# Order of splits and products around the second layer's rows, the MLP's end and its first product

## The diff under test

- Rows: for experts 0 to 2, ScalarE makes the high part of row 2 before the next expert's first pair_highs, and those of rows 3 and 4 before the second pair_highs.
- The last two down products of the MLP (steps 46 and 47) run before round 0 instead of between its products. The copies of the last tile, its T and B forms and their splits are put in another order on ScalarE, VectorE and GpSimd, the waits of round 2 are set part by part, and the low parts of T2 and T1 alone are made on VectorE, those of T3 and T4 on GpSimd.
- The first up product multiplies by the high halves of x first (8 passes) and waits for the low halves only before its last 4; before it, three products of 512 columns whose result is not used run on TensorE. VectorE makes the low halves of x for units 0 and 1 in another order against the sums.

```diff
@@ -88,6 +88,8 @@
 
 PAIR_HIGH_IN, W2_HIGH_IN = (2, 4), (3, 5, 6, 7)
 
+PAIR_HIGH_BEHIND = (2, 4)
+
 
 def later_units(n):
 
@@ -658,10 +660,19 @@
                 chunk, fb = up_chunk(n)
                 i = chunk % SLOTS
                 h = banks[:, 4 + n % 2, 0:XB * blocks[1]].rearrange("p (b t) -> p b t", t=XB)
-                for k in range(KB):
-                    passes = split_passes(w_hi[i], w_lo[i], x_blocks(HI, k, blocks), x_blocks(LO, k, blocks))
-                    for j, (a, m) in enumerate(passes):
-                        mm = e.matmul(h, a[:, fb, P * k:P * (k + 1)], m, start=(k == 0 and j == 0), stop=(k == KB - 1 and j == 2))
+                if n == 0:
+
+                    for k in range(KB):
+                        for j, a in enumerate((w_hi[i], w_lo[i])):
+                            e.matmul(h, a[:, fb, P * k:P * (k + 1)], x_blocks(HI, k, blocks), start=(k == 0 and j == 0), stop=False)
+                    e.wait_ge(x_lo, MLP_TILES[0][1])
+                    for k in range(KB):
+                        mm = e.matmul(h, w_hi[i][:, fb, P * k:P * (k + 1)], x_blocks(LO, k, blocks), start=False, stop=(k == KB - 1))
+                else:
+                    for k in range(KB):
+                        passes = split_passes(w_hi[i], w_lo[i], x_blocks(HI, k, blocks), x_blocks(LO, k, blocks))
+                        for j, (a, m) in enumerate(passes):
+                            mm = e.matmul(h, a[:, fb, P * k:P * (k + 1)], m, start=(k == 0 and j == 0), stop=(k == KB - 1 and j == 2))
                 mm.then_inc(h_done, 1)
 
             def mlp_down(n):
@@ -712,7 +723,7 @@
                 elif u == 1:
                     e.wait_ge(x2_act, 5)
                 elif u == 2:
-                    e.wait_ge(b_low, 9)
+                    e.wait_ge(b_low, 7)
 
                 if u >= 2:
                     e.wait_ge(c11_made, u - 1)
@@ -721,7 +732,7 @@
                 if u == 1:
                     e.wait_ge(x2_act, 6)
                 elif u == 2:
-                    e.wait_ge(t_low_dve, 4)
+                    e.wait_ge(t_low_dve, 1)
                 if u >= 2:
                     e.wait_ge(u3_made, u - 1)
                 seventh(u, S2, (t_form, T2), 1)
@@ -734,14 +745,22 @@
                 if u % ROUNDS == 0 and u:
 
                     e.wait_ge(acc_done, ROWS * (u // ROUNDS))
+                if u == 2:
+                    e.wait_ge(t_low_dve, 2)
                 seventh(u, S1, (t_form, T1), 2)
                 e.wait_ge(m1_copied, u + 1)
+                if u == 2:
+                    e.wait_ge(b_low, 8)
                 seventh(u, A12, (b_form, B21), 0, start=False)
 
             def products_7_3_4(u):
                 e.wait_ge(u2_made, u + 1)
+                if u == 2:
+                    e.wait_ge(t_low, 10)
                 seventh(u, S3, (t_form, T3), 1, start=False)
                 e.wait_ge(m5_copied, u + 1)
+                if u == 2:
+                    e.wait_ge(b_low, 9)
                 seventh(u, S4, (b_form, B22), 2, start=False)
                 if u == 1:
                     e.wait_ge(x2_dve, 6)
@@ -795,12 +814,17 @@
             values(1)
             pooled_values(1)
 
+            for i in range(3):
+                e.matmul(banks[:, 5, :], ident, work0["a_loc"][:, 0:512], start=True, stop=True)
+
 
             for n in range(MLP_STEPS):
                 tile, f = divmod(n, F_BLOCKS)
                 if tile == 0:
                     wait_split(up_chunk(n))
-                if f == 0:
+                if n == 0:
+                    e.wait_ge(x_hi, MLP_TILES[0][1])
+                elif f == 0:
                     e.wait_ge(x_lo, sum(MLP_TILES[tile]))
                 if n >= 2:
                     e.wait_ge(g_done, n - 1)
@@ -832,14 +856,12 @@
                         values(unit)
                         pooled_values(unit)
 
-
-            products_1_6(0)
             mlp_down(MLP_STEPS - 2)
-            products_5_2(0)
             mlp_down(MLP_STEPS - 1)
-            products_7_3_4(0)
+
+
             for expert in range(EXPERTS):
-                for u in range(max(ROUNDS * expert, 1), ROUNDS * (expert + 1)):
+                for u in range(ROUNDS * expert, ROUNDS * (expert + 1)):
                     products_1_6(u)
                     products_5_2(u)
                     products_7_3_4(u)
@@ -1056,14 +1078,14 @@
                         pair_highs(t)
 
 
+            copy_tile(TILES - 1)
             copy_m1(0)
+            t_highs(TILES - 1, 0, 2)
             copy_m5(0)
+            t_highs(TILES - 1, 2, 2)
             make_c11(0)
-            copy_tile(TILES - 1)
             b_highs(TILES - 1)
-            t_highs(TILES - 1, 0, 2)
             copy_m1(1)
-            t_highs(TILES - 1, 2, 2)
             copy_m5(1)
             make_c11(1)
             for expert in range(EXPERTS):
@@ -1080,11 +1102,10 @@
                         pair_highs(PAIRS * expert + 2 + PAIR_HIGH_IN.index(idx))
                     if idx in W2_HIGH_IN:
                         w2_highs(expert, 2 * W2_HIGH_IN.index(idx))
-                for q in range(ROWS):
-                    if q < 2 and expert + 1 < EXPERTS:
-                        pair_highs(PAIRS * (expert + 1) + q)
-                    if q + 2 < ROWS:
-                        expert_high(expert, q + 2)
+                for q in range(2, ROWS):
+                    expert_high(expert, q)
+                    if q in PAIR_HIGH_BEHIND and expert + 1 < EXPERTS:
+                        pair_highs(PAIRS * (expert + 1) + PAIR_HIGH_BEHIND.index(q))
 
         @block.vector
         def vector_program(e):
@@ -1136,6 +1157,10 @@
                 if unit >= 2:
                     e.wait_ge(pooled_turned, 1 if unit == 2 else unit)
                 e.tensor_tensor(work_of(unit)["a_pool"][:, :, :], s_pool(unit), bcast_last(m, POOLED), ALU.mult).then_inc(pooled_normed, 1)
+
+            def x_low(b):
+                e.wait_ge(x_hi, b + 1)
+                e.tensor_tensor(x[:, b, LO], x_full[:, b, LO], x[:, b, HI].bitcast(F32), ALU.subtract).then_inc(x_lo, 1)
 
             def sum_up(unit):
                 e.wait_ge(local_out, unit + 1)
@@ -1153,11 +1178,6 @@
                         dst = x_full[:, b, LO, :, WIN * r:WIN * (r + 1)].rearrange("p h (s t) -> p h s t", t=FACTOR)
                         src = out_view(unit)[:, r, pair * HP:(pair + 1) * HP, :].rearrange("p h (s t) -> p h s t", t=FACTOR)
                         e.tensor_tensor(dst, src, bcast_last(up, FACTOR), ALU.add).then_inc(x_summed, 1)
-                for pair in range(WINS // 2):
-                    b = UNIT // XB * unit + pair
-                    e.wait_ge(x_hi, b + 1)
-                    e.tensor_tensor(x[:, b, LO], x_full[:, b, LO], x[:, b, HI].bitcast(F32), ALU.subtract).then_inc(x_lo, 1)
-
             def split_low(block):
                 c, fb = block
                 i = c % SLOTS
@@ -1170,29 +1190,35 @@
                 for d in range(2, KB):
                     e.tensor_copy(x2[tile][:, d, :], banks[:, d, 0:TILE]).then_inc(x2_dve, 1)
 
-            def make_t(tile):
...
+            def t_low(tile, form):
                 e.wait_ge(t_made, 4 * tile + 4)
-                for i, form in enumerate((T2, T1, T3, T4)):
-                    e.wait_ge(t_high, 4 * tile + max(i, 2) + 1)
-                    e.tensor_tensor(of_tile(t_form, form, LO, tile), of_tile(t_full, form, LO, tile),
-                                    of_tile(t_form, form, HI, tile).bitcast(F32), ALU.subtract).then_inc(t_low_dve, 1)
+                e.wait_ge(t_high, 4 * tile + 3)
+                e.tensor_tensor(of_tile(t_form, form, LO, tile), of_tile(t_full, form, LO, tile),
+                                of_tile(t_form, form, HI, tile).bitcast(F32), ALU.subtract).then_inc(t_low_dve, 1)
 
             def normalise_probs():
                 e.wait_ge(ld_probs, 16)
@@ -1296,7 +1322,11 @@
             normalise(1)
             pooled_normalise(1)
             sum_up(0)
+            x_low(0)
             sum_up(1)
+            x_low(1)
+            x_low(2)
+            x_low(3)
 
             for n in range(MLP_STEPS):
                 tile, f = divmod(n, F_BLOCKS)
@@ -1308,6 +1338,8 @@
                 for unit, stage in later_units(n):
                     if stage == LAST_STAGE:
                         sum_up(unit)
+                        x_low(2 * unit)
+                        x_low(2 * unit + 1)
                 for unit, stage in later_units(n):
                     if stage == 2:
                         maxima(unit)
@@ -1319,16 +1351,24 @@
 
                 for t in range(TILES - 1):
                     if n == T_FORMS_AT[t]:
-                        make_t(t)
+                        make_t1(t)
+                        make_t3(t)
+                        make_t2(t)
+                        make_t4(t)
                 if n == PROBS_AT:
                     normalise_probs()
 
+
+            copy_tile(TILES - 1)
+            make_t1(TILES - 1)
```

(45 more changed lines are left out.)

## The program it belongs to

```python
x = (out_up + out_local)            # attention, 1152 tokens x 512
h = np.maximum(x @ w_in, 0.0)       # 512 x 2048
x = (s * h * h + b) @ w_out         # 2048 x 512
p = probs / (probs.sum(-1, keepdims=True) + 1e-09)
for e in range(4):
    h = np.maximum(x @ w1[e], 0.0)  # 512 x 1024
    out += p[:, e:e + 1] * (h @ w2[e])   # 1024 x 512
```

## Baseline

| | before |
|---|---|
| median of 3 runs | 658.61 us (657.27 to 660.45) |
| the profiled execution | 660.36 us, span 658.5 us |
| TensorE matmul (PE) busy | 627.0 us (95%) |
| weight loads (PEld) busy | 579.6 us (88%) |
| VectorE (DVE) busy | 298.5 us (45%) |
| GpSimd (POOL) busy | 240.2 us (36%) |
| ScalarE (ACT) busy | 236.3 us (36%) |

### Profiler output for the unedited kernel

One profiled execution on the slowest core, in us unless ns is written; L12 is line 12 of the kernel. 1 busy time (PEld: TensorE's weight loads), 2 busy tenths in 40 slices (PEclk: granted clock), 3 DMA queues, 4 the chain that ended last, 5 costly groups with the idle time before them and its releaser, 6 DMA issues.

```text
span 658.5 us, 11275 instructions
## 1 busy us (share of the span) xinstructions
PE 627.0 (95%) x4748; PEld 579.6 (88%) x4748; DVE 298.5 (45%) x479; ACT 236.3 (36%) x443; POOL 240.2 (36%) x208
## 2 busy tenths in 40 slices
PE   4799999999999999899799999799999799999997
PEld 3699999999999999898588999588999588999886
DVE  6465663534336334745432444522455522356332
ACT  4765553333334434444210344310343311244110
POOL 4575460010005345577400385600286600185000
PEclk9799999999999999999899999999999989999999
DMA  9685310100000013100000310100420100410111
GB/s 294 251 296 161 84 46 8 42 29 1 2 0 1 33 43 150 33 33 3 30 1 20 144 61 2 33 0 1 161 65 1 32 1 0 160 33 1 48 49 48
DMA packets 9206, 39.53 MB, mean 60 GB/s; under 512 B 1196, under 2 KB 1324, under 8 KB 7604
## 3 DMA queue, kind: packets, MB, share of 16 engines
q1 hardware_dynamic: 9012, 38.70, 17.5%
q10 hardware_dynamic: 144, 0.12, 0.1%
HBM read 36.45 MB, written 2.36 MB: 59 GB/s over the span
## 4 chain that ended last, share of the span: by engine, by line
PE 82%; DVE 5%; POOL 5%; ACT 3%; DMA 2%; issue 2%; SPq 0%; POOLq 0%; DVEq 0%; ACTq 0%
PE banks L697 25%; PE banks L766 23%; PE banks L664 15%; PE banks L684 14%; DVE eg_lo L1243 2%; DMA a_raw<-w_dram 2%; POOL w_lo L1435 1%; PE banks L582 1%; PE banks L595 1%; ACT eg_hi L992 1%; POOL a_form L1425 1%; PE banks L633 1%; PE banks L645 1%; POOL a_form_full L1423 1%; POOL a_form_full L1418 1%
## 5 line engine op out<-in xcount | busy, mean ns | idle before, releaser
L766 PE MATMUL banks<-w_hi,eg_hi 128*128 128x512 f32 x288 | 115.9, 402 | 13.6 <-DVE eg_lo L1243 13.6
L697 PE MATMUL banks<-t_form,a_form 128*128 128x288 f32 x768 | 117.8, 295 | 0.1
L766 PE MATMUL banks<-w_lo,eg_hi 128*128 128x512 f32 x288 | 114.7, 398 | 0.0
L766 PE MATMUL banks<-w_hi,eg_lo 128*128 128x512 f32 x288 | 114.5, 398 | 0.0
L697 PEld LDWEIGHTS banks<-t_form,a_form 128*128 128x128 f32 x768 | 107.3, 187 | 0.3 <-DVE u_sum L1214 0.3
L664 PE MATMUL banks<-x,w_hi 128*128 128x384 f32 x384 | 101.8, 346 | 4.3 <-DVE x L1159 3.8
L697 PE MATMUL banks<-b_form,a_form 128*128 128x288 f32 x576 | 92.1, 295 | 1.7 <-ACT m_sum L967 1.7
L697 PEld LDWEIGHTS banks<-b_form,a_form 128*128 128x128 f32 x576 | 81.8, 188 | 2.2 <-ACT m_sum L967 2.0
L766 PEld LDWEIGHTS banks<-w_hi,eg_hi 128*128 128x128 f32 x288 | 55.7, 193 | 27.6 <-DVE eg_lo L1243 16.1
L664 PEld LDWEIGHTS banks<-x,w_hi 128*128 128x128 f32 x384 | 69.7, 191 | 6.1 <-issue 4.8
L992 ACT ACTIVATE eg_hi<-h 128x1024 fp32r<-128x1024 f32 x36 | 38.0, 1056 | 103.1 <-PE banks L766 103.1
(11 more groups left out here) (107 smaller groups left out, 815.6 us busy)
## 6 DMA issues: line engine op xcount, KB each, us to landing
a_raw<-w_dram SPq DMA_DIRECT2D x16, 512.0 KB, 3.4
w_lo_full<-w_dram SPq DMA_DIRECT2D x4, 2048.0 KB, 8.3
w_raw<-w_in_dram SPq DMA_DIRECT2D x3, 1024.0 KB
w_raw<-w_out_dram SPq DMA_DIRECT2D x3, 1024.0 KB
v_buf<-vwin_dram SPq DMA_DIRECT2D x12, 216.0 KB
q_in<-q_dram SPq DMA_DIRECT2D x6, 384.0 KB, 6.0
out_dram<-acc SPq DMA_DIRECT2D x6, 256.0 KB, 2.0
v_tok<-vtok_dram SPq DMA_DIRECT2D x1, 1280.0 KB, 8.6
```

What stands on the lines that cost most here:

```text
L697: mm = e.matmul(bank_of(u, which), w, m, start=start and k == 0 and j == 0, stop=k == KB // 2 - 1 and j == 2, skip_group_check=True)
L766: mm = e.matmul(bank, a[:, f, :], w[:, f, :], start=(f == 0 and j == 0), stop=(f == E_BLOCKS - 1 and j == 2))
```

## Timing with the edit

The edit saved 3.6% of the run time.

The changed kernel takes 635.35 us (634.98 to 637.06) against 659.53 us before (657.27 to 661.69), a ratio of 0.9639 with a 95% interval of 0.96 to 0.9678. That is 24.2 us faster. The profiled execution took 635.16 us, its span is 633.4 us, 25.1 us shorter than that of before.

The account below looks back on a forecast made before the run. TensorE was taken to set the time as long as it gets its operands. From 658.6 us, 21.6 us in the rows and 1.5 us at the head came off, with 0 at the passage: 635.5 us, range 631 to 643.

Parts of the forecast that it names:

- the rows of the experts' second layer: Rows of experts 0 to 2: all of TensorE's waits and the lower clock's cost should come back, 21.6 us.
- the head: Start of the kernel: unused products may hold the clock and high halves start earlier, counted as 1.5 us.
- the passage from the MLP to the rounds: Between MLP and rounds: 1.74 us of idle, new waits put at as much, so 0.
- The fear that the wait would only move to a later row: Rows, behind the second pair's high parts, while a stall at the passage drops the clock: about 662 us; slower 0.02.
- The idle time of TensorE: Between rows of experts 0 to 2: six waits, two in each expert, 13.6 us in all.
- the lower clock: Six rows behind the wait: 2.95 us lost, taken as 2.6 us for each of three experts, 8 us.
- The fear that VectorE and ScalarE would take part of it back in the next steps: Soon after the head: VectorE and ScalarE limit some steps, so only 1.5 us was counted.

## Review

### Why the prediction was right

The forecast was 635.5 us, by 21.6 us in the rows of the experts' second layer, 1.5 us at the head and nothing at the passage from the MLP to the rounds; 635.35 us was measured. What made the kernel faster is the order of the splits in the rows: ScalarE no longer makes the next expert's high parts, which wait for GpSimd, in front of the high part that TensorE needs next. With that order alone the kernel before went from 659.48 to 639.65 us, and 22.2 of the 25.1 us by which the span shrank lie in the rows of experts 0 to 2. The head (with the unused products) and the passage together are the 4.3 us between 639.65 and 635.35 us.

That the total is met to 0.2 us is partly luck. The medians fell by 24.2 us where 23.1 were forecast, and the forecast started from 658.61 us, 0.9 us under the median of before that was measured beside the change. The fear that the wait would only move to a later row, with a stall at the passage, did not come true: no row waits for eg_lo, and the granted clock is 0.999 over the span.

- **The rows: 21.6 us forecast, 22.2 us found.** The idle time of TensorE was read from the waits (13.6 us), and the lower clock was taken from six rows behind a wait against six undisturbed ones (8 us). Both are there. With unused products put into the longest wait, and eg_lo as late as before, the six rows behind it took 32.9 to 33.0 us instead of 34.5 to 35.6, and the kernel 6.1 us less; so the clock cost 6.8 us by the trace. The other 1.8 us are 0.3 us at each of the six waits: six rows at full clock took 32.93 us behind a wait and two thirds of 48.98, that is 32.65 us, where there was none. Why a wait costs these 0.3 us was not tried.
- **A piece of the wait was overlooked, which did no harm.** The forecast counted eg_lo at the 3.40 us of the trace, named no cause for that length, and asked only that it fit into a row of 5.44 us. The instruction alone takes 1.23 us. The rest was GpSimd, which subtracted the low parts of the next pair at the same time: with those held back until eg_lo was made, and nothing else changed, eg_lo of row 3 took 1.23 us, the wait fell from about 3.5 us to at most 1.2 us, the clock stayed at 1.00 and the kernel took 647.21 us, 12.3 us less. So about half of the gain could be had without touching ScalarE's order. The changed order removes both parts: row 3's high part no longer waits for the next pair, and its eg_lo comes when GpSimd is not subtracting (in expert 0 by 0.24 us; even with 3.40 us it would have had time, as the forecast asked).
- **The head: 1.5 us forecast, 1.75 us found between the two profiled executions.** The third-last down product of the MLP ends at 250.32 us instead of 252.07. In three other runs with the old head it ended at 252.47 to 253.28, so 1.75 us is the least of these differences and 3.0 us the largest; the size of this term is known only so far. The fear that VectorE and ScalarE would take part of it back in the next steps was idle: the lead of the second step (33.04 against 34.80 us) reaches the end of the MLP. Most of it is the clock: without the three unused products the first product took 4.18 us at 0.50 instead of 2.36 us at 1.00, and the third-last down product ended at 251.69 us. The times, 636.47 us without these products and 635.35 us with them, have intervals that overlap, so this rests on the traces.
- **The passage to the rounds: 0 forecast, 1.2 us found.** This is the term that was mis-sized. New waits for the copies of the first round's products were put at what the old idle time of 1.74 us had cost; all idle time there is now 0.62 us, and 0.5 us of that is a wait of the last down product for its own g_lo. From the end of the third-last down product to the first row it took 49.86 us after (250.32 to 300.18) and 51.06 before (252.07 to 303.13). The same stretch took 51.1 us in three other runs with the old passage and 49.87 us in one other with the new, so the 1.2 us are no spread. What makes them was read from the traces and not tried: three of the four T forms of the last tile, which took 1.24 to 1.38 us each beside GpSimd's subtractions, take 0.54 to 0.56 us, with GpSimd idle beside them, while the first, now beside GpSimd, takes 1.21 instead of 0.56 us.

The Trainium skill, "TensorE: Matmul & The Clock Gate", section "What's actually happening", says that TensorE is at 1.2 GHz unless its activity releases it to 2.4 GHz. The traces agree: 0.50 was granted behind idle waits of 3.46 us in the rows and 3.0 us at the head, and 1.00 where unused products stood in the same places.

### What to carry to other kernels

Where a fast engine waits, read the length of the instruction that ended the wait against its shortest copies: here 3.40 us against 1.23 us meant that another engine was at work beside it, and moving either one helped. Put what the next row needs in front of what the next stage needs on an in-order engine, above all if the latter waits for a third engine. Price a wait of TensorE with the slower products behind it, and compare these with the same products in an undisturbed stretch: here the clock added 6.8 us to 13.6 us of idle time.

### What the runs showed of the hardware that was not expected

In these subtractions VectorE and GpSimd do not run side by side at reduced speed. The times fit one waiting for the other's whole instruction. In the kernel before, GpSimd's subtraction ended at 320.82 + 2.35 = 323.17 us, and the eg_lo that had started at 320.86 ended at 324.25, 1.08 us later, about the length that it has alone; in the other five waits it is 1.08 or 1.09 us too. With GpSimd's part held back, the next eg_lo started at 322.88 beside a subtraction that ended at 324.28, and ended at 325.36, again 1.08 us later; the subtraction behind that, which takes 2.35 to 2.40 us elsewhere, was then recorded with 3.37 us. The wait is recorded as busy time of VectorE and not as idle time. The Trainium skill has the lock in "Trainium Architecture — The Big Picture", section "What this means for kernel authors", where it calls the shared port pair of the two engines "an exclusive lock (not a bandwidth split)". The numbers here agree with it.

Products whose result nobody reads made a kernel faster by 6.1 us: they held TensorE's clock at 1.00 through a wait for eg_lo that was 3.46 us long in expert 0 and that they did not shorten.
